# Leaky activation formed in its bank instead of a mix product, with the division, splits, scores and attention products moved

## What was changed

The mix is gone, with its matrix, its transposed weights and its three matmuls in each tile. The first block's activation is formed as max(h, slope h): ScalarE writes slope times h to SBUF (`bent`), VectorE takes the maximum back into the bank of h, ScalarE copies that to `g_hi`, VectorE writes the difference to `g_lo`. For an alpha over 1 the column of w_in changes its sign, the row of w_out is scaled, and slope is 1/alpha; the signs come to all partitions by way of DRAM, and GpSimd multiplies w_in by them before its split. The second block's activation stays in its bank too, and ScalarE makes all its `g_hi`. The quotient y is made twice from the bank, once rounded to `y_hi`, once in the bank. GpSimd makes both parts of the attention weights and of the queries. The scores move to chunks 3 to 8 of the second block, the steps of the maximum to chunks 9 to 11 and of the sums to 12 to 14, the exponentials to chunks 4 to 13; the value products go to chunks 9, 11 and 13 and behind each of the last three down products, and the copy of the output into the next tile. For chunks 0 to 2 of the second block, all hi passes come before the lo passes, in every tile.

```diff
-    EXP_AT = {7: 0, 9: 1, 10: 2, 12: 3, 13: 4, 15: 5}
-    LO_AT = {8: 0, 10: 1, 11: 2, 13: 3, 14: 4}
-    ATTEND_AT = {11: 0, 13: 1, 14: 2}
-    QUERIES_AT = 6
-    SCORES_AT = {2: 0, 4: 1, 5: 2, 7: 3, 8: 4, 10: 5}
+    EXP_AT = {4: 0, 6: 1, 8: 2, 10: 3, 12: 4, 13: 5}
+    ATTEND_AT = {9: (0,), 11: (1,), 13: (2,)}
+    ATTEND_LAST = {13: (3,), 14: (4,), 15: (5,)}
+    OUT_AT = 5
+    SCORES_AT = {3: 0, 4: 1, 5: 2, 6: 3, 7: 4, 8: 5}
     ATTENDED_AT = 4
-    SUMS_AT = (5, 6, 7)
-    MAX_AT = (11, 12, 13)
+    SUMS_AT = (12, 13, 14)
+    MAX_AT = (9, 10, 11)
 
     FIRST_EXP_AT = {9: 0, 10: 1, 11: 2, 12: 3, 13: 4, 14: 5}
-    FIRST_LO_AT = {10: 0, 11: 1, 12: 2, 13: 3, 14: 4}
-    FIRST_ATTEND_AT = {13: 0, 14: 1, 15: 2}
-    FIRST_SUMS_AT = 6
+    FIRST_ATTEND_AT = {15: (0,)}
+    FIRST_ATTEND_LAST = {13: (1,), 14: (2, 3), 15: (4, 5)}
+    FIRST_SUMS_AT = (7, 8)
     FIRST_MAX_AT = 3
     FIRST_QUERIES_AT = 8
 
     W2_HI_AT = {3: 3, 4: 4, 5: 5, 6: 6, 7: 7}
     WARM_UP = 18
-    CAST_ON_ACT = (1, 3, 5, 7, 9, 11, 13, 15)
+    KEEP_WARM = 6
 ...
+            def sign_columns(i):
+                nc.gpsimd.tensor_tensor(w_raw[0][:, piece(i)], w_raw[0][:, piece(i)], sign_row[:, piece(i)],
+                                        ALU.mult).then_inc(up0_signed, 1)
 ...
+            def queries_hi(b):
+
+                pool.wait_ge(q_in, b * DMA + DMA)
+                pool.wait_ge(scores_done, b * KC)
+                nc.gpsimd.tensor_tensor(q_hi[:], q_raw[:], f32(ones[:, 0:1]).broadcast_to([P, TOK]),
+                                        ALU.mult).then_inc(q_hi_made, 1)
 ...
+            def weights_hi(b, c):
+                pool.wait_ge(exp_done, b * KC + (KC + c + 1))
+                if c >= A_RING:
+                    pool.wait_ge(attended, b * KC + (KC + c - A_RING + 1))
+                nc.gpsimd.tensor_tensor(a_hi[:, c % A_RING, :], s_sb[:, c, :],
+                                        f32(ones[:, 0:1]).broadcast_to([P, TOK]), ALU.mult).then_inc(pool_hi_made, 1)
+
+            def weights_lo(b, c):
+
+                if first(b):
+                    pool.wait_ge(a_hi_made, KC + c + 1)
+                else:
+                    weights_hi(b, c)
+                    pool.wait_ge(pool_hi_made, b * KC + (c + 1 - KC))
+                nc.gpsimd.tensor_tensor(a_lo[:, c % A_RING, :], s_sb[:, c, :], f32(a_hi[:, c % A_RING, :]),
+                                        ALU.subtract).then_inc(a_split, 1)
 ...
+            def split_and_sum(b):
+                for c in range(KC):
+                    weights_lo(b, c)
+                if not isinstance(b, int):
+                    queries_hi(b + 1)
+                    queries_lo(b + 2)
 ...
-            for i in range(1, PIECES):
-                pool.wait_ge(down0_weighed, i + 1)
-                weigh_rows(i, alpha_sb, w_raw[1]).then_inc(down0_scaled, 1)
+                weigh_rows(i, down_by, down_full).then_inc(down0_weighed, 1)
+            pool.wait_ge(w_in[0], DMA)
+            pool.wait_ge(w_in[2], DMA)
+            for i in range(PIECES):
+                sign_columns(i)
 ...
-            def first_scaled(j):
-
-                if j == 0:
-                    act.wait_ge(alpha_in, DMA)
-                    act.wait_ge(down0_weighed, 1)
-                nc.scalar.activation(w_raw[1][:, cols(j)], w_raw[1][:, cols(j)], ACT.Copy,
-                                     scale=alpha_sb[:, j:j + 1]).then_inc(down0_begun, 1)
-
-            def relu_hi(t, f):
+            def store_signs():
+                act.wait_ge(sign_made, 1)
+                act.dma_start(sign_rows, signs[:]).then_inc(sign_stored, DMA)
+
+            def bend(t, f):
                 act.wait_ge(up_done, t * UPS + (f + 1))
-                nc.scalar.activation(g_hi[:, f % RING, :], ps_h[:, f % RING, :], ACT.Relu).then_inc(act_done, 1)
+                nc.scalar.activation(bent[:, f % RING, :], ps_h[:, f % RING, :], ACT.Copy,
+                                     scale=slope[:, f:f + 1]).then_inc(bent_made, 1)
+
+            def begin_bend(t):
+                bend(t, 0)
+                bend(t, 1)
+                leaky_hi(t, 0)
+                bend(t, 2)
+                leaky_hi(t, 1)
+
+            def leaky_hi(t, f):
+                act.wait_ge(leaky_done, t * CH + (f + 1))
+                nc.scalar.copy(g_hi[:, f % RING, :], ps_h[:, f % RING, :]).then_inc(act_done, 1)
 
             def gelu(t, f):
                 act.wait_ge(up_done, t * UPS + (CH + f + 1))
-                nc.scalar.activation(gelu_home(t)[:, f % RING, :], ps_h[:, f % RING, :],
+                nc.scalar.activation(ps_h[:, f % RING, :], ps_h[:, f % RING, :],
                                      ACT.Gelu_apprx_sigmoid).then_inc(act_done, 1)
-                if f in CAST_ON_ACT:
-                    act.wait_ge(act_done, t * UPS + (CH + f + 1))
-                    nc.scalar.copy(g_hi[:, f % RING, :], gelu_home(t)[:, f % RING, :]).then_inc(act_cast, 1)
+
+            def gelu_hi(t, f):
+                act.wait_ge(act_done, t * UPS + (CH + f + 1))
+                nc.scalar.copy(g_hi[:, f % RING, :], ps_h[:, f % RING, :]).then_inc(act_cast, 1)
 ...
+            def output(t):
+                act.wait_ge(y_complete, t * 2 + 2)
+                if not first(t):
+                    act.wait_ge(out_stored, t * DMA)
+                nc.scalar.copy(out_sb[:], ps_y2[:]).then_inc(out_made, 1)
+
             def tile(t, attend, score):
                 exp_at = FIRST_EXP_AT if first(t) else EXP_AT
                 for f in range(LAG, CH):
-                    relu_hi(t, f)
+                    bend(t, f)
+                    leaky_hi(t, f - 1)
                     if attend and f in exp_at:
                         exponentials(t, exp_at[f])
-                        exponentials_hi(t, exp_at[f])
+                        if first(t):
+                            exponentials_hi(exp_at[f])
                     if first(t) and f == FIRST_QUERIES_AT:
-                        first_queries_hi(2)
+                        queries_hi()
+                    if not first(t) and f == OUT_AT:
+                        output(t - 1)
                     if first(t) and f in W2_HI_AT:
                         second_hi(W2_HI_AT[f])
+                leaky_hi(t, CH - 1)
 ...
+                    gelu_hi(t, f)
                 if attend:
+                    begin_bend(t + 1)
                     nc.scalar.activation(warm_out[:], warm[:], ACT.Exp)
-                    for f in range(LAG):
-                        relu_hi(t + 1, f)
-
-                act.wait_ge(y_complete, t * 2 + 2)
-                if not first(t):
-                    act.wait_ge(out_stored, t * DMA)
-                nc.scalar.copy(out_sb[:], ps_y2[:]).then_inc(out_made, 1)
 ...
-            def weights_lo(b, c):
-
-                dve.wait_ge(a_hi_made, b * KC + (KC + c + 1))
-                nc.vector.tensor_tensor(a_lo[:, c % A_RING, :], s_sb[:, c, :], f32(a_hi[:, c % A_RING, :]),
-                                        ALU.subtract).then_inc(a_split, 1)
-
-            def relu_lo(t, f):
+            def leaky(t, f):
+                dve.wait_ge(bent_made, t * CH + (f + 1))
+                nc.vector.tensor_tensor(ps_h[:, f % RING, :], ps_h[:, f % RING, :], bent[:, f % RING, :],
+                                        ALU.max).then_inc(leaky_done, 1)
+
+            def leaky_lo(t, f):
                 dve.wait_ge(act_done, t * UPS + (f + 1))
-                nc.vector.scalar_tensor_tensor(g_lo[:, f % RING, :], ps_h[:, f % RING, :], 0.0,
-                                               f32(g_hi[:, f % RING, :]), ALU.max, ALU.subtract).then_inc(g_split, 1)
-
-            def gelu_parts(t, f):
-                if f in CAST_ON_ACT:
-                    dve.wait_ge(act_cast, t * CASTS_ACT + (casts_before(f, True) + 1))
-                else:
-                    dve.wait_ge(act_done, t * UPS + (CH + f + 1))
-                    nc.vector.tensor_copy(g_hi[:, f % RING, :], gelu_home(t)[:, f % RING, :]).then_inc(dve_cast, 1)
-                    dve.wait_ge(dve_cast, t * CASTS_DVE + (casts_before(f, False) + 1))
-                nc.vector.tensor_tensor(g_lo[:, f % RING, :], gelu_home(t)[:, f % RING, :], f32(g_hi[:, f % RING, :]),
+                nc.vector.tensor_tensor(g_lo[:, f % RING, :], ps_h[:, f % RING, :], f32(g_hi[:, f % RING, :]),
+                                        ALU.subtract).then_inc(g_split, 1)
+
+            def gelu_lo(t, f):
+                dve.wait_ge(act_cast, t * CH + (f + 1))
+                nc.vector.tensor_tensor(g_lo[:, f % RING, :], ps_h[:, f % RING, :], f32(g_hi[:, f % RING, :]),
                                         ALU.subtract).then_inc(g_split, 1)
 
             def attended_lo(u):
@@ -775,35 +822,26 @@
             def divide(t):
                 dve.wait_ge(y_complete, t * 2 + 1)
                 dve.wait_ge(inv_in, t * DMA + DMA)
-                if first(t) or last(t):
```

(185 more changed lines are left out.)

74 lines of the change are left out of this document (28 added, 46 removed).

## What the kernel has to compute

```python
    kv_pool = kv.reshape(B, H // r, r, W // r, r, C).mean(axis=(2, 4))
    k = v = kv_pool.reshape(B, -1, C) @ w_sr          # 768 keys
    s = scale * (q @ k.transpose(0, 2, 1))
    s = s - s.max(-1, keepdims=True)
    a = np.exp(s)
    a /= a.sum(-1, keepdims=True) + 1e-09
    x = a @ v

    h = x @ w_in                                      # first block
    g = np.maximum(h, 0.0) + alpha * np.minimum(h, 0.0)
    x = g @ w_out

    h = x @ w_in2                                     # second block
    g = h * (1.0 / (1.0 + np.exp(-1.702 * h)))
    return g @ w_out2
```

## Where the time went without the edit

| | us |
|---|---|
| time, median of 3 runs | 1294.26 (1294.07 to 1294.51) |
| the profiled execution's own time | 1293.42 |
| its span | 1291.6 |
| TensorE busy | 1281.4 (99%) |
| TensorE's share of the chain that ended last | 98% |
| VectorE busy | 976.1 (76%) |
| ScalarE busy | 909.1 (70%) |
| GpSimd busy | 414.5 (32%) |
| mean granted TensorE clock | 0.997 of full speed |

### Profiler output for the unedited kernel

One profiled execution on the slowest core, in us unless ns is written; L12 is line 12 of the kernel. 1 busy time (PEld: TensorE's weight loads), 2 busy tenths in 40 slices (PEclk: granted clock), 3 DMA queues, 4 the chain that ended last, 5 costly groups with the idle time before them and its releaser, 6 DMA issues.

```text
span 1291.6 us, 19643 instructions
## 1 busy us (share of the span) xinstructions
PE 1281.4 (99%) x5642; PEld 1053.9 (82%) x5642; DVE 976.1 (76%) x1733; ACT 909.1 (70%) x1579; POOL 414.5 (32%) x322
## 2 busy tenths in 40 slices
PE   8999999999999999999999999999999999999998
PEld 6788888888888888888888888888888888888886
DVE  7797776877868778777687786876877868778765
ACT  4967676777677776777677777777677767777665
POOL 5924315134052250431513405225043151340400
PEclk8999999999999999999999999999999999999999
DMA  9000100000000000010000000000000000000000
GB/s 381 25 22 17 33 8 24 24 8 33 8 24 24 16 24 19 14 33 8 24 24 8 33 8 24 24 16 24 22 10 33 8 24 24 8 24 9 16 17 9
DMA packets 17935, 36.81 MB, mean 28 GB/s; under 512 B 3456, under 2 KB 3584, under 8 KB 17280
## 3 DMA queue, kind: packets, MB, share of 16 engines
q1 hardware_dynamic: 17632, 36.54, 8.1%
q10 hardware_dynamic: 288, 0.07, 0.0%
HBM read 30.22 MB, written 6.39 MB: 28 GB/s over the span
## 4 chain that ended last, share of the span: by engine, by line
PE 98%; DMA 1%; issue 0%; DVE 0%; ACT 0%; POOL 0%; SPq 0%; ACTq 0%; POOLq 0%
PE ps_y L859 14%; PE ps_y L863 14%; PE ps_y L860 14%; PE ps_h L859 14%; PE ps_h L863 14%; PE ps_h L860 14%; PE ps_x L863 3%; PE ps_x L859 3%; PE ps_x L860 3%; PE ps_s L859 2%; PE ps_s L863 2%; PE ps_s L860 2%; DMA kv_raw<-kvT 1%; PE ps_y L920 0%; DVE pooled L821 0%
## 5 line engine op out<-in xcount | busy, mean ns | idle before, releaser
L758 DVE SCALAR_TENSOR_TENSOR g_lo<-ps_h,g_hi 128x512 fp32r<-128x512 f32 x384 | 262.6, 689 | 193.5 <-ACT g_hi L543 188.4
L389 POOL TENSOR_TENSOR s_sb<-s_sb,max_sb 128x512 f32<-128x512 f32 x138 | 179.1, 1335 | 676.4 <-DMA max_sb<-max_row 676.4
L547 ACT ACTIVATE g_full<-ps_h 128x512 f32<-128x512 f32 x368 | 220.1, 599 | 180.1 <-PE ps_h L863 169.9
L543 ACT ACTIVATE g_hi<-ps_h 128x512 fp32r<-128x512 f32 x384 | 226.3, 596 | 145.6 <-PE ps_h L863 145.0
L859 PE MATMUL ps_y<-g_hi,down_hi 128*128 128x512 f32 x768 | 299.0, 389 | 0.1
L863 PE MATMUL ps_y<-g_lo,down_hi 128*128 128x512 f32 x768 | 299.1, 389 | 0.0
L860 PE MATMUL ps_y<-g_hi,down_lo 128*128 128x512 f32 x768 | 298.8, 389 | 0.0
L768 DVE TENSOR_TENSOR g_lo<-g_full,g_hi 128x512 fp32r<-128x512 f32 x368 | 252.1, 690 | 42.0 <-ACT g_hi L551 35.6
L401 POOL TENSOR_TENSOR exp_sum<-exp_sum,s_sb 128x512 f32<-128x512 f32 x92 | 140.5, 1527 | 89.8 <-ACT s_sb L516 89.1
L863 PEld LDWEIGHTS ps_y<-g_lo,down_hi 128*128 128x128 f32 x768 | 144.1, 188 | 30.7 <-DVE g_lo L768 0.6
L859 PEld LDWEIGHTS ps_y<-g_hi,down_hi 128*128 128x128 f32 x768 | 144.2, 188 | 30.4 <-issue 0.5
(11 more groups left out here) (175 smaller groups left out, 1744.5 us busy)
## 6 DMA issues: line engine op xcount, KB each, us to landing
kv_raw<-kvT SPq DMA_DIRECT2D x12, 512.0 KB, 7.0
inv_sb<-inv_row SPq DMA_DIRECT2D x24, 256.0 KB, 3.0
outT<-out_sb SPq DMA_DIRECT2D x24, 256.0 KB, 2.0
q_raw<-qT SPq DMA_DIRECT2D x23, 256.0 KB, 2.7
max_sb<-max_row SPq DMA_DIRECT2D x23, 256.0 KB, 3.0
w_raw<-w_out SPq DMA_DIRECT2D x1, 1024.0 KB, 8.5
g_full<-w_in1T SPq DMA_DIRECT2D x1, 1024.0 KB, 10.5
w_raw<-w_in SPq DMA_DIRECT2D x1, 1024.0 KB, 12.5
```

Source lines behind the costliest of these rows:

```text
L389: nc.gpsimd.tensor_tensor(s_sb[:, c, :], s_sb[:, c, :], max_sb[:], ALU.subtract).then_inc(diff_done, 1)
L543: nc.scalar.activation(g_hi[:, f % RING, :], ps_h[:, f % RING, :], ACT.Relu).then_inc(act_done, 1)
L547: nc.scalar.activation(gelu_home(t)[:, f % RING, :], ps_h[:, f % RING, :], ACT.Gelu_apprx_sigmoid).then_inc(act_done, 1)
L758: nc.vector.scalar_tensor_tensor(g_lo[:, f % RING, :], ps_h[:, f % RING, :], 0.0, f32(g_hi[:, f % RING, :]), ALU.max, ALU.subtract).then_i ...
```

## Measured

Slower: a run takes 4.6% more time than it did.

The kernel after the change takes 1354.13 us (median; 1352.51 to 1355.01) against 1294.28 us measured beside it: ratio 1.046, 95% interval 1.044 to 1.048. It is 59.9 us slower, where 8.3 us faster was predicted.

The account below looks back on a forecast made before the run. The prediction took TensorE to bound the kernel: 1294.3 - 16.3 (mix matmuls) - 1.0 (start) + 8.5 (division wait) = 1285.5 us, with small waits 1286.0, range 1280 to 1297.

Parts of the forecast that it names:

- The gain: three matmuls fewer a tile, 16.3 us.: TensorE, every tile: taking out the mix's three matmuls saves 24 x 3 x 0.227 = 16.3 us.
- The division behind a single attention product: 0.37 us a tile, 8.5 us.: Between tiles: one attention product instead of three covers VectorE's division, so TensorE waits 0.37 us, 8.5 us over 23 tiles.
- The new work on the other engines should fit.: First block: about 1.1 us a step on ScalarE (1.6 with an exponential), 1.25 on VectorE, against TensorE's 1.36; GpSimd fits too.
- The prediction's case for a slower kernel: Each tile: GpSimd's 1.53 us splits or the longer activation chain come 0.8 us late; 18 us lost, near 1304; slower 0.14.
- The start: 1 us gained.: Kernel start: 32 mix passes (4.1 us busy, 0.7 waiting) go; six matmuls and GpSimd's sign operations come; 1 us gained.

## Afterwards

### Why the prediction was wrong

**Main cause.** The change makes TensorE wait for ScalarE where the stages meet, most of all at the start of the second block. By stage, half of what was lost, 38 of 77 us, lies in the second blocks: a middle one takes 25.59 us instead of 23.88. All sixteen `g_hi` copies of that block are ScalarE's now, and in every tile the input products of chunks 0 to 2 end together, their hi passes being issued before their lo passes. ScalarE then has three pairs of activation and copy, 1.1 us each, and the activation of chunk 3, before it comes to the copy that empties the one score bank. TensorE waits 1.4 to 1.5 us for it in each of 22 tiles. With two of the sixteen copies given to VectorE, and nothing else changed, the kernel took 1326.4 us instead of 1354.1, and the second block 24.33.

That is 28 of the 76 us between the measured time and the time before less the gain that was forecast (1294.3 - 16.3 = 1278.0). The place of a table load on ScalarE has 17, the first tile's first block about 15, the later start of the second block behind the division 8; the cause of the other 8 or so, most of them in the second blocks, stays open. The leaky form of the activation is as costly as the second block's wait: with relu in its place, and all else kept, the kernel took 1324.6 us, 29.5 less. These are the table load's wait, which needs the longer chain to hurt, and the first tile's loss once more, not a further part.

Three things of the change meet in that 1.7 us of a middle second block: the additional copies, the place of the scores and the order of the passes. Fewer copies alone remove the wait. The place of the scores has at most 0.56: with the scores and VectorE's reductions at other chunks, the scores at their old ones, the second block still took 25.03 us. The order has little by itself: the kernel before the change already has it in its first tile, with half of the copies on ScalarE, and in that one tile the second block takes 24.05 us, 0.17 more than in the middle tiles. The old order together with all sixteen copies was not tried.

**The gain: three matmuls fewer a tile, 16.3 us.** Right. With two copies on VectorE, the table load back ahead of the next tile's chunks and two attention products behind the last down product, a middle first block took 27.92 us against 28.56 before, 0.64 less; three matmuls are 0.68.

**The division behind a single attention product: 0.37 us a tile, 8.5 us.** The mechanism is right, the exact size partly luck. The prediction had one wait of 0.37 us for `y_hi`. The wait is 0.26, since VectorE starts to divide 0.43 us after the last down matmul and not 0.52; the other 0.11 come from the slower start of the matmul behind a wait, which the prediction did not have. With two products behind the last down product, on top of the mended table load and the two copies on VectorE, the first block had no wait left.

**"The new work on the other engines should fit."** This step failed; it put the waits for ScalarE at nothing. It compared a mean chunk on ScalarE (1.1 to 1.6 us) with a chunk on TensorE (1.36). The rates were about right: activation and copy follow each other in 1.10 us. What it left out is the order at the seams. ScalarE's chunks of the second block do not arrive 1.36 us apart but three at once, after an idle of 3.2 us in which it could do nothing, and the score copy stands behind them. ScalarE, busy for 83% of the span, was late at two points of each middle tile, and the costlier one was a bank that TensorE needs: 1.4 to 1.5 us of waiting in 22 tiles.

**The table load.** The sum has no term for it. The prediction's case for a slower kernel let the longer chain come up to 0.8 us late in each tile, together with GpSimd's splits, without naming a load; that it then measured 0.77 us is luck. The change puts the 1.28 us load between the copies of chunks 1 and 2 of the next tile, where the longer chain (scaled copy, maximum, copy, difference) has no slack. Moved back ahead of those chunks, the load costs nothing: 1335.8 us instead of 1354.1, and 28.15 us for a middle first block instead of 28.92. With relu, a chain of two operations a chunk, the load cost nothing at the new place either: the middle first block took 28.24 us, and TensorE's only wait in it was the one for `y_hi`.

The Trainium skill's page "ScalarE: Activation LUTs", in "What ACT_TABLE_LOAD costs", gives about 1283 ns for the load and 1380 ns more for a drain, 2.66 us a switch. The trace agrees on the 1.28 us; of the drain it shows nothing here: the copy before the load ends at 656.63, and the first useful operation after it starts at 658.05, 1.42 us later in all, so the measured price of this switch is 1.42 us.

**GpSimd.** The prediction's other side feared that GpSimd's splits take 1.53 us, as its additions did before. The splits took 1.04 us (hi) and 1.29 us (lo), and TensorE waits for none of them in a middle tile.

**The start: 1 us gained.** To the first matmul of the first block 0.2 us were gained. Far more was lost behind it, in a stage that was not in the sum: the first tile's first block takes 41.49 us instead of 26.88. There ScalarE also copies the second block's weights and makes the attention weights' hi parts: four operations a chunk from chunk 9 on, in 2.25 us, against TensorE's 1.36. In addition, the copy of the fifth attention weight waits for a free buffer, that is for the first attention product, which the change puts behind chunk 15; the activation of chunk 14 stands behind that copy. ScalarE's timeline of the kernel after the change:

```profile
63.41 0.64 ACT L561 ACTIVATE s_sb<-s_sb 128x512 f32<-128x512 f32 x1
64.08 0.62 ACT L568 CAST a_hi<-s_sb 128x512 fp32r<-128x512 f32 x1
64.61 0.69 ACT L584 ACTIVATE sign_row<-ps_h,slope 128x512 f32<-128x512 f32 x1
65.19 0.58 ACT L596 CAST g_hi<-ps_h 128x512 fp32r<-128x512 f32 x1
65.66 0.64 ACT L561 ACTIVATE s_sb<-s_sb 128x512 f32<-128x512 f32 x1
67.95 0.62 ACT L568 CAST a_hi<-s_sb 128x512 fp32r<-128x512 f32 x1 [1.65 <-PE ps_x L925]
68.48 0.68 ACT L584 ACTIVATE sign_row<-ps_h,slope 128x512 f32<-128x512 f32 x1
...
72.70 0.62 ACT L568 CAST a_hi<-s_sb 128x512 fp32r<-128x512 f32 x1 [2.54 <-PE ps_x L925]
```

With relu in place of the leaky form, and the buffers and products as here, that block took 27.57 us, so the loss needs the leaky chain. How it divides among the rate of ScalarE, the buffer and TensorE's clock (last section) was not tried separately. In the other runs with the leaky chain the block took 39.6 to 40.9 us.

**The sum of it.** By stage, and against a kernel without the mix and without new waits, the second blocks lose 38 us, the first tile's first block 15.3, the middle first blocks 22 x 1.04 = 22.9, the rest 1; that is the 77.4 us by which the spans differ, the mix added (61.1 + 16.3). With two copies on VectorE, the table load moved back and two attention products behind the last down product, all together, the kernel took 1299.1 us, 1.0039 of the time before: the three waits are independent and add up. The first tile's first block alone still lost 12.7 us there, more than the remaining difference of 5; by this sum, an estimate, the kernel without that loss would be some 8 us faster than before.

### What to carry to other kernels

When work is moved onto an engine that is off the critical path, mean rates per step are not enough: look at the seams between stages, where several inputs arrive together, and write that engine's queue out from there to the first thing that the bounding engine needs. A fixed cost such as a table load belongs where the engine was waiting anyway, and its place has to be reconsidered when the chain behind it becomes longer. Compare kernels by stage and not by their total: two of the runs here shortened the wait that they aimed at, and came out slower because a neighbouring stage lost more. With the scores back at their old chunks the second block gained 0.56 us, the next first block lost 0.97, and the kernel took 1362.4 us; with eight of the copies on VectorE they were 1.26 and about 2, and it took 1370.8 us.

### What the runs showed of the hardware that was not expected

TensorE's clock fell in the first tile. The windows of the kernel after the change (stretch: us, busy us of PE, PEld, DVE, ACT, POOL with counts, granted clock, DMA share, GB/s):

```profile
66.00:68.00 2.00, 1.81 (x6) 0.85 (x6) 0.62 (x2) 0.35 (x2) 0.06 (x1) 1.00 0.04 8
68.00:70.00 2.00, 0.31 (x1) 0.32 (x2) 0.81 (x2) 2.00 (x4) 1.26 (x1) 0.97 0.00 0
70.00:72.00 2.00, 2.00 (x6) 1.21 (x5) 0.48 (x1) 0.17 (x1) 0.00 (x0) 0.50 0.00 0
```

TensorE had been interrupted again and again since chunk 9 and then had one matmul in 2 us; after that the granted clock was 0.50, the lower of its two levels (1.2 GHz), until about 80.1 us, with matmuls 0.43 us apart instead of 0.23. Some 0.2 us a matmul over the 19 matmuls that started from 69.69 to 79.72 us is an estimate of 4 us, a part of the 14.6. How long the clock stays low differs between runs of the same code: with the scores at their old chunks, which leaves this block as it is, it was back at 1.00 by 78 us, and the block took 40.29 us instead of 41.49. The Trainium skill's page "TensorE: Matmul & The Clock Gate", in "What's actually happening", says that the throttled state is the default and activity releases it; the windows agree: it came back after an unbroken run of matmuls (74.44 to 80.14 us). In the run with relu the granted clock stayed at 1.00 there.

A matmul behind a wait costs more than the wait. Those that start at 660.10, 680.78 and 687.21 us are recorded with 0.50 or 0.51 us instead of 0.39, and the next one starts 0.33 to 0.34 us after them instead of 0.23. Behind the first tile this holds for all 92 matmuls of the kernel after the change that started over 0.3 us after the one before them: the next start came 0.30 to 0.35 us later. So such a wait costs TensorE about 0.11 us on top; the second gap behind the division is this.

ScalarE's scaled copy to SBUF with a scale taken per partition took 0.71 us on average, its plain copy from the same bank 0.59 to 0.61. GpSimd's product with one broadcast column took 1.04 us, its operations on two full tiles 1.29.
